# Attention and two expert layers in one kernel: exponentials written to PSUM, the two first tiles at the head, first weights split by GpSimd alone

**Trace summary.** How to read it: one execution, slowest core, us unless ns; L and a number is a source line. 1 busy time by engine, 2 the same in 40 slices (tenths; PEclk the granted TensorE clock), 3 DMA queues, 4 the chain that set the end, 5 groups by cost and what they waited for, 6 DMA issues and landing times.

```text
span 1635.1 us, 24950 instructions
## 1 busy us (share of the span) xinstructions
PE 1613.8 (99%) x8423; PEld 1434.3 (88%) x8423; DVE 1059.8 (65%) x1717; ACT 675.5 (41%) x1371; POOL 707.4 (43%) x475
## 2 busy tenths in 40 slices
PE   6999999999999999999999999999999999999999
PEld 4887778998898899899899899889889988989988
DVE  7777577566566566876656656678655668565663
ACT  4655423344344344344334334434434434433432
POOL 3334204345345444543544534545444454453451
PEclk8999999999999999999999999999999999999999
DMA  5443301221221211212122122122121213212211
GB/s 164 148 120 120 110 1 53 78 78 51 77 76 52 77 65 64 78 52 78 52 77 77 51 77 77 51 77 77 53 70 60 77 52 110 84 52 78 77 52 39
DMA packets 70927, 121.13 MB, mean 74 GB/s; under 512 B 5824, under 2 KB 18112, under 8 KB 70848
## 3 DMA queue, kind: packets, MB, share of 16 engines
q1 hardware_dynamic: 69760, 118.02, 21.8%
q10 hardware_dynamic: 1088, 2.10, 0.4%
HBM read 116.96 MB, written 3.15 MB: 73 GB/s over the span
## 4 chain that ended last, share of the span: by engine, by line
PE 92%; DVE 6%; issue 1%; ACT 0%; DMA 0%; SPq 0%; DVEq 0%; ACTq 0%
PE h_ps L903 11%; PE h_ps L905 11%; PE h_ps L904 11%; PE y_ps L904 10%; PE y_ps L905 10%; PE y_ps L903 10%; PE x_ps L905 4%; PE x_ps L903 4%; PE x_ps L904 4%; PE pt_ps L905 2%; PE pt_ps L904 2%; PE s_ps L905 2%; PE pt_ps L903 2%; PE s_ps L903 2%; PE s_ps L904 2%; PE x_ps L639 1%
## 5 line engine op out<-in xcount | busy, mean ns | idle before, releaser
L1313 POOL TENSOR_TENSOR w_lo<-stage,w_hi 128x1024 fp32r<-128x1024 f32 x88 | 223.5, 2564 | 386.2 <-ACT w_hi L1308 386.2
L1294 POOL TENSOR_TENSOR w_ops<-stage,w_ops 128x512 fp32r<-128x512 f32 x176 | 231.6, 1327 | 339.2 <-ACT w_ops L1289 339.2
L1666 DVE SCALAR_TENSOR_TENSOR hh_lo<-work,hh_hi 128x384 fp32r<-128x384 f32 x264 | 266.5, 1014 | 95.3 <-ACT hh_hi L1588 54.7
L905 PE MATMUL y_ps<-w_hi,hh_lo 128*128 128x512 f32 x704 | 274.9, 390 | 0.0
L904 PE MATMUL y_ps<-w_lo,hh_hi 128*128 128x512 f32 x704 | 274.7, 390 | 0.0
L903 PE MATMUL y_ps<-w_hi,hh_hi 128*128 128x512 f32 x704 | 274.6, 390 | 0.0
L1560 ACT ACTIVATE work<-h_ps 128x384 f32<-128x384 f32 x88 | 43.3, 492 | 460.0 <-PE h_ps L905 460.0
L903 PE MATMUL h_ps<-x_sums,w_ops 128*128 128x384 f32 x528 | 176.9, 335 | 1.2 <-ACT work L1566 1.2
L905 PE MATMUL h_ps<-x_sums,w_ops 128*128 128x384 f32 x528 | 176.7, 335 | 0.0
L904 PE MATMUL h_ps<-x_sums,w_ops 128*128 128x384 f32 x528 | 176.6, 334 | 0.0
L905 PEld LDWEIGHTS y_ps<-w_hi,hh_lo 128*128 128x128 f32 x704 | 132.1, 188 | 27.7
(11 more groups left out here) (222 smaller groups left out, 3619.5 us busy)
## 6 DMA issues: line engine op xcount, KB each, us to landing
stage<-moe_w SPq DMA_DIRECT2D x88, 1024.0 KB, 5.0
v_sb<-v_windows SPq DMA_DIRECT2D x24, 256.0 KB, 3.3
k_raw<-k_twice SPq DMA_DIRECT2D x24, 256.0 KB, 2.9
k_sb<-k_windows SPq DMA_DIRECT2D x12, 256.0 KB, 2.8
q_raw<-q_twice SPq DMA_DIRECT2D x24, 128.0 KB, 3.2
result<-acc SPq DMA_DIRECT2D x12, 256.0 KB, 2.0
stage<-moe_w SPq DMA_DIRECT2D x4, 512.0 KB, 5.4
stage<-moe_w ACTq DMA_DIRECT2D x4, 512.0 KB, 4.2
```

What stands on the lines that cost most here:

```text
L905: return pe.matmul(dst, w_lo, m_hi, start=False, stop=last, skip_group_check=adds_on)
L1294: pool.tensor_tensor(w1_op(i, 1), RAW_OPS[i], w1_op(i, 0).bitcast(F32), ALU.subtract).then_inc(ops_done, 1)
L1313: pool.tensor_tensor(lo, raw, hi.bitcast(F32), ALU.subtract).then_inc(w2_done, 1)
L1666: dve.scalar_tensor_tensor(quarter(hh_lo, g, f, side), source, 0.0, quarter(hh_hi, g, f, side).bitcast(F32), ALU.max, ALU.subtract).then_i ...
```

**Timings so far.**

| What | us |
|---|---|
| Time, median of 3 runs | 1638.03 (1637.99 to 1638.8) |
| Profiled execution, its own time | 1636.95 |
| Its span | 1635.1 |
| TensorE (PE) busy | 1613.8 (99%) |
| VectorE (DVE), ScalarE (ACT), GpSimd (POOL) busy | 1059.8, 675.5, 707.4 |

**Task.**

```python
scores = scale * np.matmul(q, k.transpose(0, 1, 3, 2))     # 2 sequences, 8 heads, 768 tokens, head 64
keep = is_global | is_local                                # first 8 keys, or the last 96 up to the token
dist = np.where(is_global & ~is_local, float(n_local), np.abs(rel))
scores = np.where(keep, scores - slopes * dist, -1e9)
a = np.exp(scores - max(scores)); a = a / (a.sum(-1) + 1e-9)
x = a @ v                                                  # 1536 tokens x 512
# first layer: 8 experts; P = exp(x @ w_gate - max), 8 rounds of row and column division
out += P[:, e:e + 1] * (np.maximum(x @ w1[e], 0.0) @ w2[e])    # w1 512 x 1024, w2 1024 x 512
# second layer: 4 experts, the given shares divided by their sum, the same two products
```

**Patch.** The order of the tiles becomes first tile of both sequences, then the others, sequence by sequence, and every place that goes by tile follows it (tables, shares, output rows). The scores of the first twelve units lie in four PSUM banks, those of later units in two. Exponentials go back to the bank of the scores; the sum and a constant beside it are reduced, and the division's product reads PSUM and writes SBUF. A bank is free when that product is done (before: when bias and maximum were done). The first expert's W1 is loaded through ScalarE's queue and split in four pieces of 256 columns, W2 is loaded by SyncE once W1 is split, and GpSimd does both parts of all eight pieces, after the tables. All tiles from the sixth on have split scores, seven in place of six. Lines left out are marked by "...".

```diff
-    POOL_PIECES, SPLIT_UNITS, LOAD_UNITS = 2, (4, 6), (5, 7, 8, 9)
+    COLS = 2 * P
     LEAD_UNITS = FIRST_BLOCKS[0][1] // P * PAIRS
-    SPLIT_TILES = [t for t in range(5, BATCH * TILES) if t % TILES]
+    ORDER = [(b, 0) for b in range(BATCH)] + [(b, t) for b in range(BATCH) for t in range(1, TILES)]
+    SPLIT_TILES = list(range(5, BATCH * TILES))
...
+        WIDE_UNITS = LEAD_UNITS + 4
+
+        def bank_of(u):
+
+            return u % 4 if u < WIDE_UNITS else u % 2
+
+        def bank(u):
+            return [*s_ps, *y_ps][bank_of(u)]
+
+        def bank_free(pe, u):
+
+            before = [v for v in range(u) if bank_of(v) == bank_of(u)]
+            if before:
+                pe.wait_ge(norm_done, 2 * (before[-1] + 1))
+
         def probs_of(u):
             return u % 3 if u < THREE else u % 2
@@ -239,8 +256,11 @@
             return acc[m // NT][:, m % NT, :]
-        def width(t):
-            return FIRST if t == 0 else WINDOW
+        def is_first_tile(tile):
+            return ORDER[tile][1] == 0
+
+        def width(tile):
+            return FIRST if is_first_tile(tile) else WINDOW
...
-            pe.wait_ge(biased, 2 * (u - 1))
+            bank_free(pe, u)
             for par in range(2):
                 for k in (k_hi, k_lo):
-                    mm = pe.matmul(s_ps[u % 2][:, par * WINDOW:(par + 1) * WINDOW], q_parts[i % 2][:, par, :],
+                    mm = pe.matmul(bank(u)[:, par * WINDOW:(par + 1) * WINDOW], q_parts[i % 2][:, par, :],
...
-            sp.dma_start(k_sb[buf][:, :, :], k_windows[b, t, :, first:first + HALF]).then_inc(qk_in[buf], 16)
+            W = FIRST if t == 0 else WINDOW
+            sp.dma_start(k_sb[buf][:, :, 0:W], k_windows[b, t, :, first:first + HALF, 0:W]).then_inc(qk_in[buf], 16)
...
-                if s == 2:
-                    load_w1(sp, w1a, 0, 0)
-                else:
+                if s > 2:
                     load_values(sp, s - 1)
                 if s == 4:
                     load_gates(sp)
+                if s == 7:
+                    load_w2(sp)
...
         def other_masks(dve, u):
-            if u == 0:
+            if u == 2:
                 find_kept(dve, slice(SEG_A, SEG_A0))
-            if u == 1:
+            if u == 3:
                 find_distances(dve, slice(SEG_A, SEG_A0))
+            if u in (4, 5):
+                for hp in range((u - 4) * HALF, (u - 3) * HALF):
+                    build_tables(dve, hp, slice(SEG_A, SEG_A0))
...
-                build_tables(dve, hp, slice(SEG_A, SEG_A0))
...
-            sm = sums[:, u % 2, :]
-            dve.tensor_scalar(sm, sm, EPS, None, ALU.add).then_inc(norm_step, 1)
+            sm = shares_of[:, u % 2, :]
+            if u < 2:
+                dve.wait_ge(eps_done, 1)
+            dve.tensor_reduce(sm, sums[:, u % 2, :, :], AX_X, ALU.add).then_inc(norm_step, 1)
             dve.wait_ge(norm_step, 2 * u + 1)
             dve.reciprocal(sm, sm).then_inc(norm_step, 1)
             dve.wait_ge(norm_step, 2 * u + 2)
             for par in range(2):
-                pr = p_sb[probs_of(u)][:, par, 0:W]
-                dve.tensor_scalar(pr, pr, sums[:, u % 2, par:par + 1], None, ALU.mult).then_inc(norm_done, 1)
+                dve.tensor_scalar(p_sb[probs_of(u)][:, par, 0:W], bank(u)[:, par * WINDOW:par * WINDOW + W],
+                                  sm[:, par:par + 1], None, ALU.mult).then_inc(norm_done, 1)
...
         def exponentials(act, u):
-            W = width(u // PAIRS % TILES)
+            W = width(u // PAIRS)
+            act.wait_ge(biased, 2 * u + 2)
             for par in range(2):
-
-                act.wait_ge(biased, 2 * u + par + 1)
                 p = p_sb[probs_of(u)][:, par, 0:W]
-                act.activation(p, p, ACT.Exp, bias=neg_max[:, u % 2, par:par + 1],
-                               scale=-1.0, accum_out=sums[:, u % 2, par:par + 1]).then_inc(exp_done, 1)
+                act.activation(bank(u)[:, par * WINDOW:par * WINDOW + W], p, ACT.Exp, bias=neg_max[:, u % 2, par:par + 1],
+                               scale=-1.0, accum_out=sums[:, u % 2, par, 0:1]).then_inc(exp_done, 1)
...
+        def load_w1(eng):
             for j in range(KC):
-                if not (isinstance(E, int) and E == 0):
-
-                    sp.wait_ge(w_done, PIECES * E + j - KC + 1)
-                sp.dma_start(stage[:, j, :], w[e, j * P:(j + 1) * P, :]).then_inc(piece_in[j], 16)
-
-        def load_w2_piece(eng, w, e, E, j):
-
-            eng.wait_ge(w_done, PIECES * E + j + 1)
-            eng.dma_start(stage[:, j, :].rearrange("p (i d) -> p i d", i=2),
-                          w[e, 2 * j * P:2 * (j + 1) * P, :].rearrange("(i p) d -> p i d", p=P)
-                          ).then_inc(piece_in[j], 16)
-
-        def load_w2(sp, w, e, E):
+                eng.dma_start(stage[:, j, :], w1a[0, j * P:(j + 1) * P, :]).then_inc(piece_in[j], 16)
+
+        def load_w2(sp):
+
+            sp.wait_ge(w_done, KC)
             for j in range(KC):
-                load_w2_piece(sp, w, e, E, j)
-
-        def piece(p):
-
-            j = p % KC
+                sp.dma_start(stage[:, j, :].rearrange("p (i d) -> p i d", i=2),
+                             w2a[0, 2 * j * P:2 * (j + 1) * P, :].rearrange("(i p) d -> p i d", p=P)
+                             ).then_inc(piece_in[j], 16)
+
+        def first_piece(p):
+
             if p < KC:
-                return stage[:, j, :], w1_hi[:, j, :], w1_lo[:, j, :]
+                return [x[:, :, p * COLS:(p + 1) * COLS] for x in (stage, w1_hi, w1_lo)]
+            return w2_first_piece(p - KC)
+
+        def split_piece(pool, p):
+
+            if p == 0:
+                for j in range(KC):
+                    pool.wait_ge(piece_in[j], 16)
+            elif p >= KC:
+                pool.wait_ge(piece_in[p - KC], 2 * 16)
+            raw, hi, lo = first_piece(p)
+            pool.tensor_copy(hi, raw).then_inc(w_hi_done, 1)
+            pool.wait_ge(w_hi_done, p + 1)
+            pool.tensor_tensor(lo, raw, hi.bitcast(F32), ALU.subtract).then_inc(w_done, 1)
+
+        def w2_first_piece(j):
             hi, lo = (w[:, 2 * j:2 * j + 2, :].rearrange("p i d -> p (i d)") for w in (w2_hi, w2_lo))
             return stage[:, j, :], hi, lo
...
+                    if start == 0 and f % 2 == 0:
+                        pe.wait_ge(w_done, f // 2 + 1)
...
         def first_expert_scalar(act, u):
-            if u in SPLIT_UNITS:
-                split_high(act, 0, POOL_PIECES + SPLIT_UNITS.index(u))
-            if u in LOAD_UNITS:
-                load_w2_piece(act, w2a, 0, 0, LOAD_UNITS.index(u))
+            if u == 0:
+                load_w1(act)
...
         @block.gpsimd
...
+            pool.memset(sums[:, :, :, 1:2], EPS).then_inc(eps_done, 1)
             number_keys(pool)
...
-                expert_gpsimd(pool, 0)
+                pool.wait_ge(table_done, 4 * PAIRS)
+                expert_gpsimd(pool)
                 for i in range(len(split_units)):
                     split_keys(pool, i)
```

More of the change, by code:

```diff
@@ L168, in fused_attention_moe @@
         exp_done = sem("exp_done")
+        eps_done = sem("eps_done")
         norm_step = sem("norm_step")
@@ L175, in fused_attention_moe @@
         x_done = sem("x_done")
-        first_hi_done = sem("first_hi_done")
         w_hi_done = sem("w_hi_done")
@@ L215, in fused_attention_moe @@
         neg_max = sb("neg_max", [P, 2, 2])
-        sums = sb("sums", [P, 2, 2])
+        sums = sb("sums", [P, 2, 2, 2])
+        shares_of = sb("shares_of", [P, 2, 2])
         acc = [sb("acc0", [P, NT, D])]
@@ L254, in load_split @@
             i = split_units.index(u)
-            b, t, hp = u // UNITS, u // PAIRS % TILES, u % PAIRS
+            (b, t), hp = ORDER[u // PAIRS], u % PAIRS
             if i == 0:
@@ L311, in window_of @@
             tile = s * HALF // PAIRS
-            return tile // TILES, tile % TILES, s * HALF % PAIRS, s % 2
+            return (*ORDER[tile], s * HALF % PAIRS, s % 2)
         def load_queries_and_keys(sp, s):
@@ L332, in load_values, with values_loaded @@
                 sp.wait_ge(pv_done, HALF * (s - 1))
-            sp.dma_start(v_sb[buf][:, :, :],
-                         v_windows[b, t, :, :, first * P:(first + HALF) * P]).then_inc(v_in[buf], 16)
+            cols = slice(first * P, (first + HALF) * P)
+            if t == 0:
+                sp.dma_start(v_sb[buf][0:GLOBALS, 0, :], v_windows[b, t, 0:GLOBALS, 0, cols]).then_inc(v_in[buf], 16)
+                sp.dma_start(v_sb[buf][:, 1, :], v_windows[b, t, :, 1, cols]).then_inc(v_in[buf], 16)
+            else:
+                sp.dma_start(v_sb[buf][:, :, :], v_windows[b, t, :, :, cols]).then_inc(v_in[buf], 16)
+        def values_loaded(s):
+            return 16 * sum(2 if window_of(x)[1] == 0 else 1 for x in range(s % 2, s + 1, 2))
         def load_gates(sp):
             sp.dma_start(wg[:, :, :], w_gate.rearrange("(c p) e -> p c e", p=P)).then_inc(gate_in, 16)
```

(83 more changed lines are left out.)

**Outcome.** Change in run time: -0.24%.

The kernel took 1632.94 us (median of 19 runs) where the kernel before took 1637.43 us: a ratio of 0.9976, interval 0.9971 to 0.9982, 4.5 us faster. 1624 us had been forecast.

What follows compares the result with a forecast made beforehand. TensorE's work was taken as the bound from about 50 us, with VectorE, ScalarE and hand-overs pacing the lead before it. 1638 - 14 (lead) - 1.6 (split scores) + 1 (key stall) = 1623.4, rounded up to 1624 us; range 1618 to 1631.

Steps and rivals of the forecast that it cites:

- is not bound by TensorE: Lead before the first expert product at 45.27 us: VectorE, ScalarE and their hand-overs set its pace, not TensorE.
- ScalarE's pace of some 2.4 us a unit: Lead: exponentials 1.2 us, copies 0.7 us, plus hand-overs; eight and a half units end near 30 us, 14 us gained.
- a clock of 0.52 from 20 to 30 us: Lead, kernel before: granted clock in the table of stretches, noted as coming after TensorE had waited.
- the whole gain of the lead: Lead: 14 us gained, subtracted in full from the kernel's 1638 us.
- VectorE's steps no longer stretch beside GpSimd: Lead: the change removes both stretchings, mask step 2.44 us against 0.31, two-column addition 1.80 us against 0.17.
- The 1.6 us for split scores: Four more units get split scores, 0.67 us for 1.06, with one wide tile less at the old price: 1.6 us gained.
- The stall at the first split keys, 1 us: Slot at 63.7 us: split keys ready near 64.5 us, so a stall of 0 to 3 us, say 1.
- The way to a slower kernel: GpSimd's late chain stalls TensorE over 15 us at weights and keys, low clock returns: 1642 us; slower 0.03.

**Why the prediction was wrong.**

The direction was right and the size was not: 13.4 us of gain were forecast, 4.5 us measured, and 1632.94 us lies outside the range of 1618 to 1631 us.

**The step that failed: that the lead, the ten attention steps ahead of the first expert product, "is not bound by TensorE" and would run at ScalarE's pace of some 2.4 us a unit.** That sum used TensorE's durations at 2.4 GHz (narrow scores 0.69 us). After the change TensorE ran the lead at 1.2 GHz until about 36.5 us: scores 1.26, transposition 0.85, values 1.25 us, together 3.36 us a unit, which is the measured pace, without a gap. The first expert product came at 40.91 us, 4.4 us earlier than before and not 14; these 9.6 us are the main cause of the small gain. The table before the change had shown the warning, a clock of 0.52 from 20 to 30 us; it was read as a result of waiting that would go with the waits.

That the level was at fault was shown by keeping TensorE at work in the lead with products of ones that nobody reads: the level stayed at 2.4 GHz, a unit took 2.30 us, and the first product came at 35.09 us, 5.8 us earlier, although work was added. The kernel took 1630.53 us (0.9956 of before, 0.9939 to 0.9972, where the changed kernel is at 0.9976, 0.9971 to 0.9982; the intervals just touch, so it is the 5.8 us at the first product that decide). The same program unchanged, in an execution in which the level rose at about 44 us, had its first product at 43.14 us and took 2.4 us longer than the profiled one. What is left between 35.09 us and the forecast can be estimated from the filled kernel's trace: its added products take 0.44 us in each of six units and it waits 1.57 us for queries, 4.2 us together, which would put the first product near 31 us. No run shows a lead at 2.4 GHz without the added products.

**A second step failed: the sum carried the whole gain of the lead to the end of the kernel.** From the first expert product to the end of the profiled execution the kernel before took 1591.7 us, the changed one 1593.6, and the one with the filled lead 1595.2 us. So even the filled kernel, with its first product 10.2 us earlier than before, was only 7.3 us faster in the medians and 6.65 us between the profiled executions. Two of the places where it was lost in the changed kernel are told below.

The Trainium skill says ("TensorE: Matmul & The Clock Gate", section "The HAM clock gate (the "warmup" mystery)") that the throttled state is the default and activity releases it. The trace agrees in part only: with the waits filled the high level held, in the one profile of that kernel, but in the kernel after TensorE was recorded busy without a gap from 12.6 to 36.5 us and stayed low. The Trainium skill warns in the same section that the records of the throttle can be unreliable; the trace agrees, with a granted clock of 1.00 beside scores of 2.08 us that take 1.13 us at the high level.

**The 4.4 us that were gained.** Right in kind. VectorE's steps no longer stretch beside GpSimd (the mask step 0.28 us for 2.44, the sum 0.15 us for 1.80), and the 5.59 us in which TensorE waited before 23.63 us are gone. Two parts of the change work together here. With the late split of the weights alone, in the kernel before, unit 5 was 7.5 us ahead, and then VectorE's products in SBUF took 3.35 and 4.54 us beside GpSimd in place of 0.62, and the kernel took 1636.90 us, no different from before. With the whole change except the exponentials in PSUM it took 1635.39 us, 2.9 us more than with them. The new order of the tiles and the exponentials in PSUM were not run by themselves, so their shares are open. The Trainium skill says ("SBUF — State Buffer", section "SBUF: two separate sides") that VectorE and GpSimd share a pair of SBUF ports as an exclusive lock, held for a whole instruction; the trace agrees: the products that took 4.54 us ended at 36.7 us, as GpSimd's subtractions did (36.6 us), and those that read PSUM kept to 0.88 us.

**The 1.6 us for split scores were counted twice.** Four wide units became narrow in the lead, which the sum for the lead had used already. In the slots, the tile that was new among the split ones had been narrow (scores 0.69 us) and became wide and split (0.67 to 0.72 us): no gain in the scores, and a loss around them. The chain of waits, kernel after, shows it (start us, length us, engine, tile, line):

```profile
101.58 0.72 PE s_ps L325 x4
102.30 0.45 PE pt_ps L656 x4
...
103.96 0.89 DVE p_sb L570 x2
104.98 0.72 PE s_ps L325 x4
```

Between these lines lie bias, maximum and exponentials. The next scores wait for the bank, which is free only when the product at 103.96 us is done: a ring of 3.40 us, where the narrow slots of before were 3.1 to 3.3 us apart, TensorE's own work. From 86 to 126 us TensorE waited six times for such a product, 2.3 us in all, and twice for GpSimd's keys, 0.5 us. Between units 21 and 26 the kernel after lost 1.5 us and later won back some of it: 1.0 us net between units 17 and 30. With the exponentials in SBUF these five slots took 17.05 us, in place of 17.45 with them in PSUM and 15.96 before, so the ring is a part of the loss only; the rest was not separated.

**The stall at the first split keys, 1 us, did not come**: they were ready at 68.8 us, 4 us later than forecast, and used at 74.23 us, since that step was late by 10 us. A cost that was not in the sum came in its place, the same ring in the wide slots. With two banks a bank is held until the product that reads the exponentials is done, so product (0.89 us), scores (1.10 us), transposition, bias and maximum follow one another, and the slots from 52 to 70 us are 3.75 us apart on average in place of 3.56: about 1 us over five slots. With the exponentials in SBUF and the bank free after the maximum the slots behind 60 us were 3.50 us apart.

**The way to a slower kernel** (stalls of over 15 us at weights and keys) did not occur; the low level did, without such stalls.

The sum as measured, in the profiled pair: 4.4 us in the lead, -1.0 in the wide slots, -1.0 up to unit 30, +0.4 before the first of the four phases, 2.8 us there; the two profiled executions differ by 1636.95 - 1634.46 = 2.5 us. The medians differ by 4.5 us. The moment at which the level rises can make such a difference (2.4 us between two profiles of one program), but no median execution was profiled, so the 2 us are not traced.

**What to carry to other kernels.**

Before a stretch is forecast, price it at both levels of TensorE, from rows at each: a stretch whose waits are removed can turn into TensorE's own work at 1.2 GHz. Read the level from the durations of equal products, not from the column of the clock alone. When work of GpSimd is moved in time, ask which SBUF instructions of VectorE it will meet next; here moving it paid only together with operands that don't meet it. Before an early gain is carried to the end of a kernel, follow what a bank waits for in the steps behind it. And when an item is saved in one place, see whether the sum for another place has it already.

**What was not expected of the hardware.**

- TensorE stayed at 1.2 GHz for 24 us without a recorded gap (12.6 to 36.5 us, in a second profile to about 44 us), and reached 2.4 GHz only when wide scores had taken the place of narrow ones (wide from 28.26 us on). With 20 products at the start it came back at about 32 us, with the exponentials in SBUF at about 31 us, each time behind the first wide scores (29.40 and 28.06 us). Whether they are what raised it is open; both kernels with the old order of tiles reached the high level early with the same eight products at the start, before at about 9.7 us and the one with the late split at about 13 us.
- With 20 products of ones at the start the high level was there for scores at 7.92 us (eight instructions in 1.15 us, 2.29 us in the kernel after) and lost by 14 us. With 14 and filled waits it was held in one profile across a wait of 1.57 us, and with more filling it was lost after one of 1.74 us. What decides was not settled.
- A product of two times 256 columns took 0.62 us from SBUF alone, up to 4.54 us beside GpSimd, and 0.88 us from PSUM in every row read here, with GpSimd at work or not; of the 96 single products of the kernel after none took over 0.49 us.
